# Fused attention and two feed-forward layers: v's averages, casts and turned tiles put in another order

## What was changed

The changes are four. In the prologue GpSimd averages v for pairs 1 and 3 and VectorE for pairs 0 and 2 (before: GpSimd 2 and 3, VectorE 0 and 1), and VectorE flips pair 2 without an average ahead of it, with pair 2's average behind the flip of pair 3. ScalarE's prologue copies the down tiles of pairs 2 and 3 ahead of casts of x. For the overlapped units whose following unit stands in the first two blocks, VectorE's average of v stands two places behind the following unit's start, where it stood one place ahead of it (in the first block) or at it (in the second). In the first block ScalarE casts a weight piece ahead of the attention steps of the same place.

```diff
@@ Unit
+        self.v_averaged = following + 2 if overlapped and following // PLACES < 2 else None
@@ schedule
-        unit.v_averaged = max(unit.flipped, last.put_out + 1 if last and last.overlapped else 0)
+        if unit.v_averaged is None:
+            unit.v_averaged = max(unit.flipped, last.put_out + 1 if last and last.overlapped else 0)
@@ gpsimd
-                pool.wait_ge(v_halved, k - POOL_AVERAGES + 1)
+                pool.wait_ge(v_halved, k // 2 + 1)
...
             normalise(0, 0, 0)
             normalise(1, 1, 0)
-            average_v(2)
+            average_v(1)
             normalise(2, 2, 0)
             normalise(3, 3, 0)
             average_v(3)
@@ scalar, prologue
             turn_local(0, 2, 0)
+            copy_down_t(0, 2, 0)
             split_x_hi(0, 0, 0)
-            copy_down_t(0, 2, 0)
             turn_local(0, 3, 0)
+            copy_down_t(0, 3, 0)
             split_x_hi(0, 1, 0)
-            copy_down_t(0, 3, 0)
+            split_x_hi(0, 2, 0)
             first_weights_hi(2)
-            split_x_hi(0, 2, 0)
+            split_x_hi(0, 3, 0)
             first_weights_hi(3)
-            split_x_hi(0, 3, 0)
             first_weights_hi(4)
@@ scalar, first_block
                     if has_attention(j):
-                        attention(PLACES * j + p)
                         piece = EARLY_PIECES + p
                         if not j and piece < P1:
                             first_weights_hi(piece)
+                        attention(PLACES * j + p)
@@ vector, prologue
             average_v(0, 0)
             reciprocals(0, 2, 0)
-            average_v(0, 1)
             reciprocals(0, 3, 0)
             flip_local(0, 2, 0)
             add_up(0, 0, 0)
             flip_local(0, 3, 0)
+            average_v(0, 2)
             add_up(0, 1, 0)
@@ tensor, pair_outputs
-                if mode or k < POOL_AVERAGES:
+                if mode:
                     pe.wait_ge(v_averaged, q + 1)
+                elif k % 2:
+                    pe.wait_ge(v_averaged_pool, k // 2 + 1)
                 else:
-                    pe.wait_ge(v_averaged_pool, k - POOL_AVERAGES + 1)
+                    pe.wait_ge(v_averaged, k // 2 + 1)
```

## The program it belongs to

```python
def _attn_ref(q, k, v):                       # 4 batches, 8 heads, 576 positions, 64 wide
    q_d = q.reshape(B, H, Sd, 4, D).mean(axis=3)   # k_d and v_d likewise: averages of four rows
    out_d = sm_attn(q_d, k_d, v_d)            # softmax attention over 144 averaged rows
    out_up = np.repeat(out_d, 4, axis=2)
    # local attention: softmax over the keys with |i - j| < 4
    out_local = np.matmul(attn, v)
    return out_up + out_local

def reference(...):
    x = attention output as (2304, 512)
    g = x @ w_gate                            # 512 x 1536
    x = (silu(g) * (x @ w_val)) @ w_out       # 1536 x 512
    h = x @ w_in                              # 512 x 2048
    g = np.maximum(h, 0.0) + alpha * np.minimum(h, 0.0)
    return g @ w_out                          # 2048 x 512
```

## Baseline

| what | value |
|---|---|
| time, median of 3 | 945.27 us |
| the profiled execution's own time | 944.62 us |
| its span | 942.6 us |
| TensorE (PE) busy | 925.4 us, 98% |
| VectorE (DVE) busy | 503.9 us, 53% |
| ScalarE (ACT) busy | 275.3 us, 29% |
| GpSimd (POOL) busy | 138.9 us, 15% |
| VectorE busy in 50 to 80 us | 28.54 of 30 us |
| TensorE busy in 10 to 20 us | 3.69 of 10 us |

### One profiled run, no edit

One profiled execution on the slowest core, in us unless ns is written; L12 is line 12 of the kernel. 1 busy time (PEld: TensorE's weight loads), 2 busy tenths in 40 slices (PEclk: granted clock), 3 DMA queues, 4 the chain that ended last, 5 costly groups with the idle time before them and its releaser, 6 DMA issues.

```text
span 942.6 us, 18796 instructions
## 1 busy us (share of the span) xinstructions
PE 925.4 (98%) x7752; PEld 819.2 (87%) x7752; DVE 503.9 (53%) x951; ACT 275.3 (29%) x692; POOL 138.9 (15%) x167
## 2 busy tenths in 40 slices
PE   4999999999999999999999999999999999999998
PEld 3899999999999998888899999888888888888886
DVE  8799777545466765453334555444444344444343
ACT  5665444322233433222224432111112111111111
POOL 7876011000011000000016530000000000000000
PEclk9999999999999999999999999999999999999999
DMA  9763323211122222100044430100020020001001
GB/s 271 248 206 98 111 82 103 85 50 41 42 82 97 81 72 86 41 22 14 1 134 134 135 102 1 67 1 0 4 87 1 1 89 2 0 1 45 1 1 45
DMA packets 30691, 63.21 MB, mean 67 GB/s; under 512 B 3344, under 2 KB 10768, under 8 KB 30608
## 3 DMA queue, kind: packets, MB, share of 16 engines
q1 hardware_dynamic: 30608, 62.02, 20.6%
HBM read 52.57 MB, written 9.44 MB: 66 GB/s over the span
## 4 chain that ended last, share of the span: by engine, by line
PE 89%; DVE 1%; issue 0%; ACT 0%; DVEq 0%; ACTq 0%
PE ps L1114 50%; PE ps L1159 21%; PE ps L1142 14%; PE ps L1062 1%; PE ps L998 1%; PE ps L1008 1%; PE ps L1075 1%; PE ps L1046 1%; ACT turned_one L616 0%; DVE v_d_one L784 0%; DVE hidden L946 0%; DVE x_lo L851 0%; DVE y_sb L984 0%; DVE row_max L810 0%; ACT down L598 0%
## 5 line engine op out<-in xcount | busy, mean ns | idle before, releaser
L688 ACT CAST h_hi<-hidden 128x512 fp32r<-128x512 f32 (+4 forms) x152 | 83.2, 548 | 417.9 <-DVE hidden L966 328.1
L1114 PE MATMUL ps<-x_hi,w_hi 128*128 128x416 f32 (+3 forms) x573 | 198.4, 346 | 0.2 <-issue 0.2
L1114 PE MATMUL ps<-x_lo,w_hi 128*128 128x416 f32 (+3 forms) x573 | 192.6, 336 | 0.0
L1114 PE MATMUL ps<-x_hi,w_lo 128*128 128x416 f32 (+3 forms) x573 | 192.5, 336 | 0.0
L930 DVE TENSOR_TENSOR h_lo<-hidden,h_hi 128x512 fp32r<-128x512 f32 (+4 forms) x152 | 109.5, 720 | 67.8 <-ACT h_hi L688 67.8
L963 DVE TENSOR_SCALAR gated<-ps,alpha_sb 128x512 f32<-128x512 f32 (+1 forms) x80 | 55.8, 698 | 162.2 <-PE ps L1114 162.2
L1114 PEld LDWEIGHTS ps<-x_hi,w_hi 128*128 128x128 f32 x573 | 107.6, 188 | 6.6 <-issue 0.5
L1159 PE MATMUL ps<-w_hi,h_hi 128*128 128x512 f32 x288 | 112.2, 390 | 0.0
L1159 PE MATMUL ps<-w_hi,h_lo 128*128 128x512 f32 x288 | 112.2, 390 | 0.0
L1159 PE MATMUL ps<-w_lo,h_hi 128*128 128x512 f32 x288 | 112.0, 389 | 0.0
L1114 PEld LDWEIGHTS ps<-x_hi,w_lo 128*128 128x128 f32 x573 | 107.7, 188 | 4.1
(11 more groups left out here) (141 smaller groups left out, 1341.4 us busy)
## 6 DMA issues: line engine op xcount, KB each, us to landing
w_home<-w SPq DMA_DIRECT2D x68, 256.0 KB, 4.0
qk<-qk SPq DMA_DIRECT2D x30, 436.0 KB, 3.9
vsrc_one<-vsrc SPq DMA_DIRECT2D x58, 144.0 KB
vwin<-vwin SPq DMA_DIRECT2D x30, 192.0 KB, 2.4
x_raw<-y_t SPq DMA_DIRECT2D x4, 1024.0 KB, 6.6
out<-y_sb SPq DMA_DIRECT2D x3, 1024.0 KB, 5.5
y_t<-y_sb SPq DMA_DIRECT2D x2, 832.0 KB, 4.5
y_t<-y_sb SPq DMA_DIRECT2D x2, 576.0 KB, 3.9
```

The costliest lines, as they stand in the source:

```text
L688: nc.scalar.copy(h_hi[r][:, 0:width], hidden[r][:, 0:width]).then_inc(h_hi_ready, 1)
L1114: mm = nc.tensor.matmul(out_ps, w[:, piece, 128 * k:128 * k + 128], x_parts[low][:, k, :], start=(k == 0 and n == 0), stop=(k == KC - 1 an ...
```

## Measured

The edit hardly moved the run time (-0.22%).

| | kernel before | kernel after |
|---|---|---|
| time, median of 20 | 945.27 us (944.32 to 946.11) | 942.87 us (941.47 to 945.50) |
| ratio | | 0.9978, 95% interval 0.9971 to 0.9985 |
| the profiled execution's own time | 944.62 us | 945.21 us |
| its span | 942.6 us | 943.2 us |
| VectorE busy in 50 to 80 us | 28.54 of 30 us | 25.67 of 30 us |

The change makes the kernel 0.22% faster, 2.4 us by the medians. The profiled execution of the kernel after is one of its slowest, so its span can't be set against the span of before; its stretches can.

A forecast was written before the change was run, and what follows sets the result against it. VectorE was taken to pace the first block, with TensorE busy throughout behind it and the prologue open too. Prologue 1.4 us and first block 1.2 us make 2.6 off 945.3: 942.7 us, range 941.0 to 944.6.

The forecast's parts named there:

- The first block's mechanism: First block: with the cast ahead of the exponentials, GpSimd's subtraction falls under VectorE's maxima; VectorE's subtraction falls from 1.32 to about 0.45 us.
- The block's gain: First block: VectorE's 12.17 us per six places against TensorE's 11.84; 0.33 us per unit to win, counted as 1.2 us.
- the maxima aren't stretched: First block: VectorE's maxima don't lengthen when GpSimd's subtraction falls under them; part of the 1.2 us.
- the average's move leaves VectorE's sum as it is: First block: moving v's average two places changes the order of VectorE's work, not its sum; no size of its own.
- the prologue's 1.4 us: Prologue: GpSimd averages pair 1, already there, instead of pair 2; third pair's normalised tile 1.3 to 1.7 us sooner, 1.4 counted.
- the first half: Prologue: third pair's reciprocals ready at 17.86 us, so GpSimd's normalised tile comes 1.3 to 1.7 us sooner.
- the order of the loads costs nothing: DMA order: pieces held behind the later reload of v are cast four or more places afterwards, so no cost.
- The slower way: First block: GpSimd's subtractions shift onto VectorE's other SBUF work, about 0.9 us in each of five units; 948.0 us; slower 0.07.

The follow-up runs named there:

- such halves: The kernel before with each of GpSimd's subtractions of a weight piece made as two instructions of half the columns: 944.35 us, ratio 0.9992 (0.9983 to 1.0001).

## Review

### Why the prediction was right, and where its terms were not

The time was forecast at 942.7 us and measured at 942.87 (from 945.27). The first block's mechanism was right. That the total came out so close was luck, because two terms erred in opposite directions: the prologue gave 0.7 to 0.9 us where 1.4 was counted, the first block about 2.0 where 1.2 was counted.

- **The main cause is the first block.** There VectorE was busy almost without a pause and set a turn of 12.18 us per six places, stretched by GpSimd: a subtraction of 0.44 us took 1.32, and the small sum, an operation on 128x8 elements, took 1.09 us instead of 0.17, each while GpSimd was subtracting a weight piece. After the change both are short, VectorE is busy 10.52 us in a turn instead of 11.51, TensorE 11.77 of 11.77 us, and the turn is TensorE's. With the two edits of the first block alone and the old prologue the kernel takes 0.9979 of the time before (0.9971 to 0.9988), 2.0 us.
- **The block's gain was sized too small.** The forecast took 11.84 us as TensorE's turn, from the second block's 10.24 us and one group of matmuls; it measured 11.77. And it set the current turn at 12.17 us and the win at 0.33 us per unit; the later turns gave 0.41 each. Over the first block's six turns the casts alone give 70.94 less 69.20, 1.7 us.
- **The casts do most of what was forecast.** Made ahead of the exponentials they let GpSimd's subtractions fall under VectorE's maxima, and alone they give 0.9983 (0.9974 to 0.9992), 1.6 us. The forecast said that the maxima aren't stretched. The reductions aren't (0.36 and 0.44 us before and after), but the operation that negates the maximum is: 0.17 us before, 0.72 us with the casts alone, 1.31 us in the changed kernel.
- **That the average's move leaves VectorE's sum as it is was wrong.** With it alone VectorE's busy time in a turn fell from 11.51 to 10.44 us, for the average, whose duration beside GpSimd stays at 1.2 us, now fills the time of GpSimd's subtraction ahead of the small sum. Alone it also reaches 11.77 us, but in its profile it costs 1.8 us in the first two turns, and beside the casts it adds nothing: the kernel without it took 942.38 us. The two edits win the same thing, since behind either of them TensorE sets the pace.
- **The step that failed is the prologue's 1.4 us.** It said that GpSimd normalises the third pair 1.3 to 1.7 us sooner because the reciprocals are ready at 17.86 us, and that the later steps follow closely. In two profiles the first half failed: GpSimd's average (begun at 15.96 us in one of them) stretched one of VectorE's operations on 72x2 elements from 0.22 to 1.22 us, the reciprocals ended at 19.11 us, and the step between the second and the third pair's transposes fell from 5.03 to 4.31 us only. In another v landed only at 18.2 us, and GpSimd waited 1.51 us for it. In a fourth the step did fall, to 3.31 us, but TensorE then stopped for 1.30 us and the first products came no sooner (26.34 us, 26.35 before). With the prologue alone the kernel took 0.9993 (0.9985 to 1.0002), and put beside the block's two edits it took 942.41 us against 943.35 without it.
- **That the order of the loads costs nothing failed in one profile.** With the average moved, v's reload and the next load of q and k behind it go out later; VectorE waited 1.94 us for that load, and one turn took 12.14 us instead of 11.76.
- **The slower way, the subtractions shifted onto other work, was real but paid for.** The shift onto the negated maximum is 1.14 us per unit in the changed kernel, more than the 0.9 that was feared, yet VectorE's busy time still falls by 1.0 us in a turn. With the casts alone the small sum is still stretched too, 1.18 us; there it costs nothing, since VectorE has time left. (The terms given for this way, five stalls of 0.9 us less 1.4, add up to 948.4 us and not to 948.0.)
- **The runs of the changed kernel lie further apart, but that isn't shown to be the change.** Its 20 runs span 4.0 us, those of the kernel before 1.8; measured again beside the experiments the kernel before spans 2.7, 2.8 and 3.8 us, and seven runs of the changed one 2.2. One source of such differences is shown: in the profiled execution, which took 945.21 us, TensorE ran at the lower level until 36.8 us with 29 matmuls 0.24 us apart instead of 13; at 0.11 us each the sixteen more are 1.8 us, and its first turn took 11.83 us. In a second profile of the same kernel it was 13 matmuls, a first turn of 10.34 us and 943.74 us.

The stretches agree with what the Trainium skill says in "SBUF — State Buffer", section "Who interferes with whom": a VectorE instruction with two SBUF inputs contends with a GpSimd instruction that reads SBUF, and a tensor_reduce never does. Here the subtraction with two SBUF inputs went from 0.44 to 1.32 us, and the average, a tensor_reduce, took 1.17 to 1.22 us with and without GpSimd beside it.

What stays open: why the clock rose at 30.4 us in one execution and at 36.8 in another (three extra matmuls in the idle time brought it forward to 23.9 us or sooner, and it fell again at 30.5 us behind an idle stretch), what the stops of TensorE without a releaser are, and why the moved average alone costs in the first two turns. For the last there is a clue only. In its chain TensorE waits 0.5 us for the average itself, which stands behind a subtraction of 1.33 us that is still stretched; with the casts moved too that subtraction takes 0.44 us, TensorE doesn't wait there, and the two turns take 22.14 us.

### What to carry to other kernels

When VectorE sets the pace and GpSimd shares its time, look at the duration of the smallest VectorE operations: an operation on 128x8 elements that takes a microsecond, and 0.17 us elsewhere, is a stretch. Moving a cast, or a reduce (not stretched here), so that GpSimd's work falls under another kind of operation can win back the stretch, until the next engine binds. Look also where the stretch goes: here a part of it went to the smallest operation between the reductions. Count edits that remove the same excess once, not twice. Before an early step is moved to a less loaded engine, ask what that engine's work will stretch at its new time: here it took back up to half of the gain. Before an operation that frees a buffer is moved, ask which loads wait behind that buffer's reload.

### What the runs showed of the hardware that had not been expected

- A VectorE operation can be held over several GpSimd instructions that follow each other without a pause: a subtraction took 3.37 us over four instructions of 0.7 us each (2.81 us in all). But it isn't always: of the same kernel's other operations beside such halves, one took 0.77 us and one 0.33 us.
- A granted clock of 0.50 goes with matmuls of 288 columns 0.24 us apart, 1.00 with 0.13. In eight of the fourteen profiles the matmuls show the same step while the clock column says 1.00 on both sides of it. The spacing of equal matmuls is the safer sign.
- TensorE's clock can fall again after it has risen. In one profile it fell at about 12.5 us, within a stop of 3.55 us; with three extra matmuls ahead, TensorE was busy for 0.86 of the 2 us from 28 to 30 us, and the granted clock was 0.50 from 30.5 us on.
- One late load on an engine with a fixed list costs more than its own lateness: with v's loads ahead of two weight pieces, GpSimd waited 3.61 us for a piece while its normalising stood queued behind it, and the kernel took 946.28 us, slower than before any change.
